# Delta rule on two pairs of PSUM banks, with one bank for the dense layer's first product

**Profiler page.** One profiled execution on the slowest core, in us unless ns is written; L12 is line 12 of the kernel. 1 busy time (PEld: TensorE's weight loads), 2 busy tenths in 40 slices (PEclk: granted clock), 3 DMA queues, 4 the chain that ended last, 5 costly groups with the idle time before them and its releaser, 6 DMA issues.

```text
span 933.8 us, 27531 instructions
## 1 busy us (share of the span) xinstructions
PE 889.0 (95%) x11114; PEld 754.4 (81%) x11115; DVE 457.9 (49%) x948; ACT 429.0 (46%) x801; POOL 194.0 (21%) x146
## 2 busy tenths in 40 slices
PE   4678999999999999999999999989999999999998
PEld 4577778787878787878788887768989898898987
DVE  6999578745774577457722243352224232232221
ACT  4235854854385438543743465613332333333232
POOL 3000000000000000000000032627667460575211
PEclk9779999999999999999999999989999999999999
DMA  8009756743674367436543677328667452552100
GB/s 332 4 7 336 308 198 229 303 140 136 209 274 138 138 217 267 137 138 185 210 139 122 221 284 289 107 62 286 215 251 296 149 202 76 197 210 83 61 24 6
DMA packets 33154, 167.68 MB, mean 180 GB/s; under 512 B 4862, under 2 KB 8100, under 8 KB 27170
## 3 DMA queue, kind: packets, MB, share of 16 engines
q1 hardware_dynamic: 26402, 136.47, 41.0%
q0 software_dynamic: 6560, 29.70, 8.9%
q10 hardware_dynamic: 96, 0.10, 0.0%
HBM read 143.04 MB, written 23.40 MB: 178 GB/s over the span
## 4 chain that ended last, share of the span: by engine, by line
PE 86%; DVE 8%; issue 2%; ACT 1%; DMA 1%; POOL 1%; ACTq 0%; DVEq 0%; POOLq 0%
PE HP L1248 7%; PE ACC L1261 7%; PE HP L1250 6%; PE HP L1249 6%; PE ACC L1262 6%; PE ACC L1263 6%; PE HP L1638 5%; PE ACC L1670 4%; PE ACC L1669 4%; PE ACC L1671 4%; PE HP L1640 4%; PE HP L1639 4%; PE P L1649 3%; PE P L1126 2%; PE P L1168 1%
## 5 line engine op out<-in xcount | busy, mean ns | idle before, releaser
L394 POOL TENSOR_TENSOR we_l<-raw_e,we_h 128x768 fp32r<-128x768 f32 x16 | 29.7, 1872 | 567.9 <-ACT we_h L531 567.9
L497 ACT ACTIVATE relu<-HP 128x512 f32<-128x512 f32 x96 | 57.4, 598 | 185.0 <-PE HP L1250 184.9
L813 DVE TENSOR_TENSOR h_l<-h,h_h 128x512 fp32r<-128x512 f32 x96 | 66.4, 692 | 137.2 <-ACT h_h L505 137.2
L1261 PE MATMUL ACC<-h_h,ring 128*128 128x512 f32 x288 | 117.0, 406 | 2.8 <-DVE h_l L813 2.8
L1248 PE MATMUL HP<-x_h,ring 128*128 128x512 f32 x288 | 117.8, 409 | 1.6 <-DVE x_l L806 1.6
L1250 PE MATMUL HP<-x_l,ring 128*128 128x512 f32 x288 | 112.7, 391 | 0.0
L1263 PE MATMUL ACC<-h_l,ring 128*128 128x512 f32 x288 | 112.6, 391 | 0.0
L1249 PE MATMUL HP<-x_h,ring 128*128 128x512 f32 x288 | 112.5, 391 | 0.0
L1262 PE MATMUL ACC<-h_h,ring 128*128 128x512 f32 x288 | 112.5, 391 | 0.0
L1480 POOL TENSOR_TENSOR we_l<-raw_e,we_h 128x1536 fp32r<-128x1536 f32 (+2 forms) x24 | 84.1, 3523 | 19.7 <-DMA we_h<-in_w 19.3
L1582 DVE TENSOR_TENSOR hT_l<-P,hT_h 128x512 fp32r<-128x512 f32 x60 | 38.6, 686 | 95.0 <-ACT hT_h L1531 95.0
(11 more groups left out here) (224 smaller groups left out, 1706.6 us busy)
## 6 DMA issues: line engine op xcount, KB each, us to landing
ring<-w_scratch SPq DMA_DIRECT2D x80, 768.0 KB, 4.5
raw_e<-in_w SPq DMA_DIRECT2D x16, 1536.0 KB, 6.9
w_scratch<-ring SPq DMA_DIRECT2D x16, 768.0 KB, 4.8
we_h<-in_w POOLq DMA_DIRECT2D x6, 1536.0 KB, 9.3
kT<-in_kT SPq DMA_DIRECT2D x6, 1024.0 KB, 9.1
kk<-in_k SPq DMA_DIRECT2D x6, 1024.0 KB, 6.7
qT<-in_qT SPq DMA_DIRECT2D x6, 1024.0 KB, 8.5
we_h<-in_w POOLq DMA_DIRECT2D x6, 1024.0 KB, 6.2
```

Source lines behind the costliest of these rows:

```text
L1261: pe.matmul(ACC[m][:, :], wout_h[:, cols], h_h[n % 2][:, :], start=f == 0, stop=False)
```

**Starting point.**

| of the profiled execution | before |
|---|---|
| its time / its span | 935.66 us / 933.8 us |
| PE busy | 889.0 us (95%) |
| PE weight load busy | 754.4 us (81%) |
| VectorE (DVE) / ScalarE (ACT) / GpSimd (POOL) busy | 457.9 / 429.0 / 194.0 us |
| PE busy in 100:200, 200:300, 300:400, 400:500, 500:600 us | 97.51, 99.27, 99.34, 99.50, 99.11 us |
| DVE busy in 200:300 / ACT busy in 200:300 | 61.92 / 55.69 us |
| chain that ended last, by engine | PE 86%, DVE 8%, issue 2% |

**Reference program.**

```python
def _attn_ref(q, k, v, beta):            # (4, 8, 768, 48)
    k_n = k / (np.linalg.norm(k, axis=-1, keepdims=True) + 1e-06)
    for t in range(S):
        y[:, :, t] = np.einsum('bhd,bhde->bhe', q[:, :, t], state)
        v_old = np.einsum('bhde,bhd->bhe', state, kt)
        state = state + bt * np.einsum('bhd,bhe->bhde', kt, vt - v_old)
# x = y as 3072 tokens x 384
h = np.maximum(x @ w_in, 0.0); x = h * h @ w_out            # 384 -> 2048 -> 384
logits = x @ w_gate; e = argmax(logits)                     # 8 experts
out = softmax(logits)[e] * (np.maximum(x @ w1[e], 0.0) @ w2[e])   # 384 -> 1024 -> 384
```

**Change tried.** The dense layer's up product uses one bank, HP[0]. The bank it gives up, HP[1], and AUX form a second pair Q, in which keys on state, solve and state update are made; P keeps Grams, scores, outputs and the block inversion. Gram and scores of a quarter of the heads come out of one product, the keys of a chunk against keys and queries side by side (128 columns), and one VectorE operation masks both. The solve goes round all four quadrants. Logits use four column groups of 32 tokens, ranks six matmuls in place of eight. The slots are set anew, the lag is 14 half steps, and the gate's work moves to earlier steps. U, the state and the keys are 48 wide, not padded to 64.

```diff
-LAG = 12
+LAG = 14
+    Q = (HP[1], AUX)
 # TensorE: the merged product
+        def grams_and_scores(t, par, quarter):
+            if par == quarter == 0:
+                pe.wait_ge(in_kT[t % 2], 16 * (t // 2) + 16)
+                pe.wait_ge(in_q[t % 2], 16 * (t // 2) + 16)
+                pe.wait_ge(n_copied, 2 * t)
+            else:
+                pe.wait_ge(lm_done, lm_before(t, par, quarter))
+            cols = slice(HC * par, HC * (par + 1))
+            for i in range(4):
+                for g in range(2):
+                    for half in range(2):
+                        r, p = rows_of(half), 8 * g + 4 * quarter + i
+                        last = pe.matmul(P[g][half_of(half ^ g), 2 * HC * i:2 * HC * (i + 1)], kT[t % 2][r, p, cols],
+                                         kq[t % 2][r, :, p, cols], start=True, stop=True)
+            last.then_inc(gs_done, 1)
 # VectorE: one mask for both
+        def rows_and_scores(t, par, quarter):
+            dve.wait_ge(gs_done, 4 * (t - 2) + 2 * par + quarter + 1)
 ...
+            for g in range(2):
+                heads = slice(8 * g + 4 * quarter, 8 * g + 4 * (quarter + 1))
+                dve.tensor_tensor(LM[:, par:at + 1:at - par, heads, :],
+                                  P[g][:, :].rearrange("p (h w c) -> p w h c", h=4, w=2),
+                                  masks[:, :, :].unsqueeze(2).broadcast_to([128, 2, 4, HC]),
+                                  ALU.mult).then_inc(lm_done, 1)
 # TensorE: the solve
-            for g in range(2):
-                for i in range(8):
+            for i in range(8):
+                for odd in range(2):
                     for half in range(2):
-                        r, p = half_of(half ^ g), 8 * g + i
-                        last = pe.matmul(P[g][r, D * i:D * (i + 1)], TT[r, NP * par + p, :], R[r, p, :],
+                        p = 2 * i + odd
+                        row = half ^ p // 8
+                        r = half_of(row)
+                        last = pe.matmul(banks[odd][half_of(row ^ odd), D * i:D * (i + 1)], TT[r, NP * par + p, :], R[r, p, :],
 # TensorE: dense layer and gate
-            after(pe, relu_done, n - 1)
+            after(pe, relu_done, n)
-                pe.matmul(HP[n % 2][:, :], win_h[:, cols], x_h[:, k, :], start=k == 0, stop=False)
+                pe.matmul(HP[0][:, :], win_h[:, cols], x_h[:, k, :], start=k == 0, stop=False)
-                for half in range(2):
-                    tokens = slice(C * b + HC * half, C * b + HC * (half + 1))
-                    last = pe.matmul(AUX[half_of(half), DM + NE * b:DM + NE * (b + 1)], x1T[:, m, tokens], wg[:, m, :],
+                for n in range(C // BLK):
+                    tokens = slice(C * b + BLK * n, C * b + BLK * (n + 1))
+                    last = pe.matmul(AUX[block_rows(n), DM + NE * b:DM + NE * (b + 1)], x1T[:, m, tokens], wg[:, m, :],
-            for b in range(1, B):
-                pe.matmul(RK[:, NE * b:], ones[:, :], cols[:, 0:NE * (B - b)], start=False, stop=False)
-            for b in range(B):
-                last = pe.matmul(ADD, ones[:, :], cols[:, NE * b:NE * (b + 1)], start=False, stop=b == B - 1)
+            pe.matmul(ADD, ones[:, :], cols[:, NE * (B - 1):], start=False, stop=False)
+            pe.matmul(RK[:, NE:], ones[:, :], cols[:, 0:NE * (B - 1)], start=False, stop=False)
+            for b in range(2, B + 1):
+                last = pe.matmul(RK_ADD[:, NE * b:], ones[:, :], cols[:, 0:NE * (B + 1 - b)], start=False, stop=b == B)
 # TensorE: the slots
             if s == 0:
                 keys_on_state(t, 0)
-            elif s == 1 and more:
-                gram(t + 1, 0, P)
             elif s == 2:
                 solve(t, 0)
-            elif s == 3 and more:
-                gram(t + 1, 1, P)
             elif s == 4:
                 update_state(t, 0)
-            elif s == 5:
-                scores(t, 0)
             elif s == 6:
                 keys_on_state(t, 1)
-            elif s == 7:
-                outputs(t, 0)
             elif s == 8:
                 solve(t, 1)
-            elif s == 9:
-                scores(t, 1)
-            elif s == 10 and more:
-                update_state(t, 1)
-            elif s == 12:
+                outputs(t, 0)
+            elif s == 10:
+                if more:
+                    update_state(t, 1)
                 outputs(t, 1)
-            elif s == 23 and more:
+            elif s == 26 and more:
                 below_blocks(t + 1)
-            elif s == 26 and more:
+            elif s == 29 and more:
                 beside_blocks(t + 1)
+            if s in (0, 2, 4, 6) and more:
+                grams_and_scores(t + 1, s // 4, s // 2 % 2)
 # TensorE: the gate of the tile before
-            if dt >= 1 and f in (2, 3):
-                for b in range(2 * f - 4, 2 * f - 2):
+            if dt >= 1 and f == 1:
+                for b in range(B):
                     gate_logits(dt - 1, b)
-            if dt >= 1 and f == 5:
+            if dt >= 1 and f == 3:
                 ranks(dt - 1)
-            if dt >= 1 and 7 <= f < 7 + B:
-                turn(dt - 1, f - 7)
+            if dt >= 1 and 3 <= f < 3 + B:
+                turn(dt - 1, f - 3)
 # ScalarE: exponentials at f == 2 (was 5), turned from f == 3 (was 7)
 # VectorE: choose at f == 2 (was 4), gates at f == 3 (was 6), places stay behind them
+            if dt >= 1 and f == 2:
+                choose(dt - 1)
+            if dt >= 1 and f == 3:
+                gates(dt - 1)
             if dt >= 1 and f == 4:
-                choose(dt - 1)
-            if dt >= 1 and f == 6:
-                gates(dt - 1)
                 places(dt - 1)
 # VectorE: the substitution of the next tile's inverse
-            if 6 <= s < 6 + NROW // 2 and more:
-                substitute(t + 1, 2 * (s - 6) + 1, 2 * (s - 6) + 3)
+            if 9 <= s < 9 + NROW // 2 and more:
+                substitute(t + 1, 2 * (s - 9) + 1, 2 * (s - 9) + 3)
```

More of the change, by code:

```diff
@@ L138, in front @@
     here, last_x1, parts = late["here"], late["last_x1"], late["parts"]
-    kT, qT, kk, vv, sq, beta = (delta[n] for n in ("kT", "qT", "kk", "vv", "sq", "beta"))
-    Lm, MT, TT, prod, R, U, St, y3 = (delta[n] for n in ("Lm", "MT", "TT", "prod", "R", "U", "St", "y3"))
+    kq, kk, vv, beta = (delta[n] for n in ("kq", "kk", "vv", "beta"))
+    kT, qT = ([both[:, n, :, :] for both in kq] for n in range(2))
+    LM, TT, prod, R, U, St, y3 = (delta[n] for n in ("LM", "TT", "prod", "R", "U", "St", "y3"))
+    Lm = LM[:, 0:2, :, :].rearrange("p a h c -> p (a h) c")
+    MT = [LM[:, 2 + n, :, :] for n in range(NMT)]
     blk, Xt, Xn, C1 = delta["blocks"]
@@ L145, in front @@
     XT_halves = XT_wide[:, :].rearrange("p (b x) -> p b x", b=2)[:, :, 0:HALF * BLK].rearrange("p b (c i) -> p b c i", i=BLK)
-    stril, triu, small = delta["stril"], delta["triu"], delta["small"]
+    masks, small = delta["masks"], delta["small"]
+    stril, triu = (masks[:, n, :] for n in range(2))
     we_h, we_l, raw_e, raw_in, hi_in, lo_done = experts
@@ L169, in front @@
     in_kT, in_k = [sem(f"in_kT{p}") for p in range(2)], [sem(f"in_k{p}") for p in range(2)]
-    in_v, in_q, in_beta = sem("in_v"), sem("in_q"), sem("in_beta")
+    in_q = [sem(f"in_q{p}") for p in range(2)]
+    in_v, in_beta = sem("in_v"), sem("in_beta")
+    gs_done, lm_done = sem("gs_done"), sem("lm_done")
     consts, zeros, from_state, root_ready = sem("consts"), sem("zeros"), sem("from_state"), sem("root_ready")
@@ L227, in per_pair, with squares_of, lm_before, wait_rows_of_L @@
         return bank[:, 0:8 * width].rearrange("p (h d) -> p h d", h=8)
+    def squares_of(t):
+        return sq_first if t < 2 else sq_later
+    def lm_before(t, par, quarters=0):
+        return 8 * (t - 2) + 4 * par + 2 * quarters
+    def wait_rows_of_L(engine, t, par):
+        if t < 2:
+            engine.wait_ge(l_done, 4 * t + 2 * par + 2)
+        else:
+            engine.wait_ge(lm_done, lm_before(t, par, 2))
+    def wait_scores(engine, c):
+        if c < 4:
+            engine.wait_ge(mt_done, 2 * c + 2)
+        else:
+            engine.wait_ge(lm_done, lm_before(c // 2, c % 2, 2))
     def block_freed(engine, n):
@@ L337, in _ @@
                     values(p + 1)
-                if fp == 7 and p < NCH:
+                if fp == 6 and p < NCH:
                     rows(p)
-                if fp == 8 and p + 2 < NCH:
+                if fp == 7 and p + 2 < NCH:
                     keys(p + 2)
-                if fp == 10 and p + 1 < NCH:
-                    queries(p + 1)
-                if fp == 11 and p + 2 < NCH:
+                if fp == 9 and p + 2 < NCH:
                     keys_T(p + 2)
-            if f == 12 and dt >= 1:
+                if fp == 10 and p + 2 < NCH:
+                    queries(p + 2)
+            if f == 9 and dt >= 1:
                 store_x1(dt - 1, x1[:, :, :])
@@ L465, in copy_N, with copy_U @@
             last.then_inc(n_copied, 1)
```

(136 more changed lines are left out.)

149 lines of the change are left out of this document (78 added, 71 removed).

**Predicted.** From about 100 to 585 us the kernel was taken as bound by TensorE. Savings of 9.7, 5.6, 5 and 2 us made together -22 us, against +3 us allowed; forecast 920 us, with 909 to 932 holding it 8 times in 10.

**Effect.** The edit hardly moved the run time (+0.47%).

The changed kernel takes 943.7 us (median of 14 runs) against 938.7 us of the kernel before (14 runs): a ratio of 1.0047, 95% interval 1.0029 to 1.0065. It is slower by half a per cent, where 920 us were forecast.

The account below looks back on a forecast made before the run.

Parts of the forecast that it names:

- What the small products save is paid out in full, as long as no new wait opens: Delta pieces slotted into the dense layer's TensorE stream: their cost is paid in full, so savings should be too.
- The solve: Delta rule's solve, re-tiled from two quadrants to all four: 1.16 us a call like the scores, -9.7 us.
- Grams and scores in one product: Tiles 2 to 5, 512 instructions of 128 columns instead of 1,024 of 64: cost 13 us, between 9.3 and 18.6; -5.6 us.
- Boundaries: Switches between delta pieces and dense matmuls: estimated 0.2 us each, six fewer a tile over four to five tiles, -5 us.
- Logits and ranks: Logits (8.7 us before) and ranks on TensorE: may give -2 us.
- I allow +3 us: Allowance for ScalarE holding a relu back behind VectorE with one HP bank, and for the substitution moving later.
- The strongest way to slower: ScalarE's queue exposes relu by about 1 us in a third of 96 steps: about 950 us; slower overall given 0.07.

**Why the prediction was wrong.**

**The main cause.** The savings came, and TensorE lost more than that to waits: in the dense stage 22.8 us of work went, and 29.8 us of idle time and slow clock came. About half of the loss, 14.1 us, is one mechanism, the supply of instructions. The change puts the delta rule's pieces behind each other, so that up to 384 small instructions stand in a row in TensorE's stream, and instructions did not arrive that fast: idle time that no semaphore explains rose from 1.7 to 15.8 us between 85 and 620 us. In the traces of the kernel before, of the changed kernel and of six variants, every such gap in the dense layer (51 of them) ends 1.2 to 1.6 us after a 16 KB block has landed on the instruction queue. With the outputs put back into slots of their own, and ScalarE's copies of them with them, their gaps fell from 8.3 to 0.4 us and the time from 943.7 to 935.4 us. With the stream shifted by 128 instructions, the long gaps moved to other matmuls. The Trainium skill, "Runtime: NRT & Kernel Launch", section "Instruction fetch mechanics", says that instructions come in 16 KiB blocks of 256, and that crossing a block is mostly hidden; the blocks agree with this trace (packets of 16 KB, one to 254 recorded instructions of TensorE), "mostly hidden" does not: up to 3.05 us each in the changed kernel.

**The second loss, the clock.** Five times in the dense stage TensorE went to 1.2 GHz, in or behind gaps of 1.8 to 3.1 us, where the kernel before kept 2.4 GHz from 100 to 600 us. Dense matmuls then follow each other at 0.42 us and not 0.236: +8.3 us. The Trainium skill, "TensorE: Matmul & The Clock Gate", part 1, says that the array's clock has these two levels, set by how busy the array was; the trace agrees, with a granted clock of 0.5 in these stretches and 1.0 outside them. With the outputs apart, the extra time was 2.1 us.

**The third loss, ScalarE's queue.** The turned tile waited 7.2 us for ScalarE, whose copy stood behind 5.2 us of inversion copies. With one turn moved to another bank, the kernel took 940.9 us and not 943.7, a difference that the noise does not clearly tell from none, since the up product then waited 6.7 us for the relu: with one HP bank, a late relu holds up the next up product. With the outputs apart, the turn moved and the first tile's scores set apart, that wait was 8.4 us, and moving ScalarE's squares one step on cut it to 3.3 us and the time from 932.1 to 928.5 us.

**Step by step:**

- "What the small products save is paid out in full, as long as no new wait opens": the condition failed. The work fell by 22.8 us, counted in the two traces from each matmul's start to the next, close to the 22 forecast; idle time rose by 21.5 us. That the sums agree is partly luck: terms that came out too small by 7.0 us in all (the merged product and the boundaries) were made up by the solve, the logits and savings that had not been forecast.
- The solve, -9.7 us forecast: right, -10.8.
- Grams and scores in one product, -5.6 forecast: -1.0. The merged product's 512 instructions of 128 columns took 17.6 us, 34 ns each; those of 64 columns had taken 9.3 us, 18 ns each. It cost nearly by the column, close to the upper bound of 18.6 us that the prediction named, and only the number of instructions fell.
- Boundaries, -5 forecast: -2.6, by dense matmuls at full clock.
- Logits and ranks, -2 forecast: -4.4. Not forecast: the state update, -2.8. Its weights are now 48 columns wide, not 64, and it stands in the other pair of banks; which of the two did it was not tried apart.
- "I allow +3 us" for ScalarE held back behind VectorE: this is the step that failed. Waits and clock took 29.8 us, about ten times that. About half of it came from the supply of instructions, which had no term in the sum at all; the trace of the kernel before showed it in three "issue" gaps of 0.4 to 0.65 us inside groups, and the prediction took the 1.1 us of "issue" in its own rows for about nothing. The clock had no term either, and what ScalarE held up was first the turn (7.2 us), behind its own copies and not behind VectorE.
- The strongest way to slower, the relu exposed by about 1 us in a third of the steps (950 us): the side was right, the mechanism was not. Waits for the relu were 1.1 us in the changed kernel; they grew to 8.4 us only when the other gaps were taken away.

**The other way round.** With the outputs, one turn, the first tile's scores and the squares set apart, the same change takes 928.5 us, 0.9871 of the kernel before (0.9829 to 0.9913). TensorE is still idle for 17.9 us of its dense stage, against 7.3 before the change: 10.6 us more, where 3 were allowed. It misses the 920 by 8.5 us.

**Left open.** Of the changed kernel's seven gaps of 1.4 to 3.1 us without a wait, one (1.54 us) follows 256 instructions that had taken 10.5 us; with the outputs set apart it came again, of the same length at the same matmul group. Its block landed late for a reason that the trace does not show. Of the extra time at half clock, 4.0 us stand in or behind instruction gaps and 4.3 us behind the turn's wait, by the order in the trace; the two were not tried apart.

**What to carry to other kernels.**

When small matmuls are slotted into a dense stream, the pieces also spread the demand for instructions; merging them can save array time and still lose it to the supply. Count the instructions, weight loads included, that stand in a row, and look for "issue" gaps inside groups that hold no wait: in the traces here, 256 instructions in 1.5 to 3.2 us left gaps of 0.8 to 4.4 us, in 4.1 us gaps of 2.2 us, and in 4.4 to 6.6 us gaps of 0.2 to 0.7 us, where they left any. Of the nine rows of 384 in the changed kernel, four held such a gap; once the stream was shifted by half a block, four others did. And before a double buffer is given up, look at the longest run of other work in front of its reader's queue, not at that engine's mean idle time.

**What the runs showed of the hardware.**

- Where TensorE stood still without a wait in the dense stage, it went on 1.2 to 1.6 us after the landing of an instruction block, in 51 gaps of eight traces. The block's packet mostly takes about 1.0 us.
- Gaps of 1.8 to 3.1 us stood at or ahead of each fall of the granted clock to 1.2 GHz in the changed kernel's dense stage; others of such a length, 2.28 us at 151.03 us for one, were followed by none.
- A quadrant matmul of 128 columns costs 34 ns and one of 64 columns 18 ns in a row of them, both in 32-bit floats. In the kernel before, with weights 64 columns wide, 48 and 64 columns cost the same (11.5 us for 640 products of keys on state, 11.6 us for 640 scores).
